# Low parts of weights, joined decays and first carries made by GpSimd in a fused attention, channel-mixing and gating kernel

## The edit

GpSimd takes over the low part of every weight chunk, and, for all super-units but the first, the first carry and all six joins of decays (2 to 64 positions), in one block at `W:s`. VectorE keeps these for super-unit 0, where all joins now come ahead of the first carry and the carry is cut into its r half and its k half, each waiting for its own load. The decays over 64 positions get a buffer of their own. The load of w for super-unit 0 is issued ahead of r and k. ORDER is another list; its beginning is shown.

```diff
     ORDER = """
-    F:0 W:0 L2:0 c:0 r:2 F:1 L1:0 k:2 L4:0 W:1 L8:0 v:0 i:0 c:1 L2:1 w:0 L1:1 F:2 d:2 L4:1 W:2 c:2 L16:0 r:3 c:3
-    L8:1 L2:2 c:4 L4:2 w:1 v:1 L16:1 L32:0 L8:2 w:2 w:3 c:5 T:0 k:3 d:3 L16:2 L32:1 L32:2 c:6 D:0 T:1 R:0 L1:2 c:7
+    F:0 r:2 W:0 F:1 c:0 L2:0 L1:0 k:2 W:1 i:0 L1:1 L4:0 d:2 L2:1 w:0 L8:0 v:0 c:1 L4:1 F:2 L16:0 c:2 r:3 L8:1 W:2
+    L2:2 w:1 w:2 c:3 c:4 L32:0 L4:2 c:5 v:1 L16:1 L8:2 k:3 L16:2 T:0 d:3 L32:1 c:6 T:1 D:0 c:7 c:8 L32:2 R:0 w:3 w:4
...
+        chunk_decay = sb("chunk_decay", [P, SUPERS, PH])
...
+            if m == CH:
+                return chunk_decay[0:RD, s % SUPERS, :]
...
-            load_rk(0)
             load_w(0)
+            load_rk(0)
             sp.dma_start(own_masks[:, :], mask_d).then_inc(mask_in, 16)
...
+            def join_decays(s):
+
+                pool.wait_ge(decay_in[home(s)], 16 * max(s - 1, 1))
+                need(pool, next_done[CH // 2], tenant(s))
+                need(pool, st_done, states_until(s - SUPERS, chunks_of(s - SUPERS)) if s >= SUPERS else 0)
+                for m in JOINS:
+                    if m > 2:
+                        pool.wait_ge(decay_done[m // 2], s)
+                    two = decays(s, m // 2).rearrange("p (n two) -> p n two", two=2)
+                    nc.gpsimd.tensor_tensor(decays(s, m), two[:, :, 0], two[:, :, 1], ALU.mult).then_inc(decay_done[m], 1)
+
+            def first_level_carry(s):
+
+                both = both_sides(s, 1)
+                pool.wait_ge(rk_in[landing(s)], loaded(s))
+                pool.wait_ge(plain_done, s + 1)
+                pool.wait_ge(decay_in[home(s)], 16 * max(s - 1, 1))
+                nc.gpsimd.tensor_tensor(both, both, decay_of_both(s, 1), ALU.mult).then_inc(next_done[1], 1)
+
+            def split_weight(n):
+
+                name, c0, cols, _ = chunks[n]
+                pool.wait_ge(w_hi, n + 1)
+                nc.gpsimd.tensor_tensor(wt[name][:, LO, c0:c0 + cols], raw(n),
+                                        wt[name][:, HI, c0:c0 + cols].bitcast(F32), ALU.subtract).then_inc(w_lo, 1)
+
             for kind, n, name in PROGRAM:
+                if kind == "weight":
+                    split_weight(n)
+                if kind == "att" and name == "W" and n:
+                    first_level_carry(n)
+                    join_decays(n)
                 if kind == "att" and name == "D" and n >= SUPERS:
                     states(n)
...
-            def split_weight(n):
-
-                name, c0, cols, _ = chunks[n]
-                dve.wait_ge(w_hi, n + 1)
-                nc.vector.tensor_tensor(wt[name][:, LO, c0:c0 + cols], raw(n),
-                                        wt[name][:, HI, c0:c0 + cols].bitcast(F32), ALU.subtract).then_inc(w_lo, 1)
-
-            def join_decays(s, m):
...
-                mul(decays(s, m), two[:, :, 0], two[:, :, 1]).then_inc(decay_done[m], 1)
+            def first_joins():
+
+                dve.wait_ge(decay_in[home(0)], 16)
+                for n, m in enumerate(JOINS):
...
+                    mul(decays(0, m), two[:, :, 0], two[:, :, 1]).then_inc(first_joined, 1)
+
+            def first_carry():
+
+                both, decay = both_sides(0, 1), decay_of_both(0, 1)
+                dve.wait_ge(first_r_in, 16)
+                dve.wait_ge(plain_done, 1)
+                mul(both[:, 0], both[:, 0], decay[:, 0]).then_inc(first_carried, 1)
+                dve.wait_ge(rk_in[landing(0)], 16)
+                mul(both[:, 1], both[:, 1], decay[:, 1]).then_inc(first_carried, 1)
...
                 elif name == "W":
-                    carry(s, 1)
-                    join_decays(s, 2)
-                    join_decays(s, 4)
+                    if s == 0:
+                        first_joins()
+                        first_carry()
...
                     carry(s, m)
-                    if 4 * m <= CH:
-                        join_decays(s, 4 * m)
```

More of the change, by code:

```diff
@@ L37 @@
 LEVELS = (1, 2, 4, 8, 16, 32)
+JOINS = LEVELS[1:] + (CH,)
 RING, ACC = 0, 2
@@ L58 @@
 ORDER = """
-    F:0 W:0 L2:0 c:0 r:2 F:1 L1:0 k:2 L4:0 W:1 L8:0 v:0 i:0 c:1 L2:1 w:0 L1:1 F:2 d:2 L4:1 W:2 c:2 L16:0 r:3 c:3
-    L8:1 L2:2 c:4 L4:2 w:1 v:1 L16:1 L32:0 L8:2 w:2 w:3 c:5 T:0 k:3 d:3 L16:2 L32:1 L32:2 c:6 D:0 T:1 R:0 L1:2 c:7
-    c:8 w:4 w:5 T:2 D:1 R:1 w:6 w:7 A:0 v:2 w:8 B:0 Z:0 A:1 c:9 F:3 B:1 Z:1 r:4 D:2 R:2 q:0 c:10 v:3 L1:3 P:0 A:2
-    k:4 W:3 w:9 w:10 B:2 Z:2 L2:3 P:1 L4:3 c:11 G1.0.0.0 G1.0.0.1 P:2 L8:3 c:13 U.0.0.0 L16:3 c:12 c:14 c:15
-    C1.0.0.0 w:11 w:12 w:13 w:14 C1.0.0.1 F:4 L32:3 C2.0.0.0 w:15 c:16 C1.0.0.2 W:4 c:17 C2.0.0.1 T:3 C1.0.0.3 L2:4
@@ L64 @@
[L64 to L93, removed]
@@ L94 @@
-    gate.3.1.1 C2.3.2.3 S.3.1.0 M.3.1.1 S.3.1.1 C1.3.2.5 C2.3.2.4 C2.3.2.5 X.3.2.0 tap.3.2.0 O.3.1.0 tap.3.2.1
-    O.3.1.1 tap.3.2.2 gate.3.2.0 tap.3.2.3 V.3.2.0 M.3.2.0 tap.3.2.4 gate.3.2.1 S.3.2.0 M.3.2.1 S.3.2.1 O.3.2.0
+    F:0 r:2 W:0 F:1 c:0 L2:0 L1:0 k:2 W:1 i:0 L1:1 L4:0 d:2 L2:1 w:0 L8:0 v:0 c:1 L4:1 F:2 L16:0 c:2 r:3 L8:1 W:2
+    L2:2 w:1 w:2 c:3 c:4 L32:0 L4:2 c:5 v:1 L16:1 L8:2 k:3 L16:2 T:0 d:3 L32:1 c:6 T:1 D:0 c:7 c:8 L32:2 R:0 w:3 w:4
+    v:2 w:5 D:1 L1:2 T:2 A:0 w:6 R:1 c:9 w:7 B:0 A:1 B:1 F:3 Z:0 c:10 w:8 L1:3 v:3 r:4 Z:1 P:0 D:2 R:2 k:4 P:1 W:3
@@ new lines @@
+    L2:3 w:9 A:2 B:2 c:11 Z:2 L4:3 w:10 c:13 G1.0.0.0 P:2 q:0 G1.0.0.1 L8:3 U.0.0.0 L16:3 c:12 C1.0.0.0 w:11 w:12
+    w:13 c:14 w:14 w:15 L32:3 C1.0.0.1 F:4 c:15 T:3 C2.0.0.0 c:16 C1.0.0.2 W:4 C2.0.0.1 C1.0.0.3 D:3 w:16 c:17 c:18
+    L2:4 C1.0.0.4 w:17 C2.0.0.2 C2.0.0.3 C2.0.0.4 L4:4 C1.0.0.5 L1:4 c:19 L8:4 w:18 C2.0.0.5 X.0.0.0 U.0.1.0 A:3
+    tap.0.0.0 tap.0.0.1 tap.0.0.2 w:19 L16:4 C1.0.1.0 C1.0.1.1 tap.0.0.3 B:3 C2.0.1.0 Z:3 V.0.0.0 gate.0.0.0 M.0.0.0
+    tap.0.0.4 gate.0.0.1 M.0.0.1 L32:4 S.0.0.0 C1.0.1.2 S.0.0.1 C2.0.1.1 O.0.0.0 F:5 C2.0.1.2 W:5 C1.0.1.3 T:4
@@ new lines @@
+    C1.0.1.4 D:4 L2:5 C1.0.1.5 C2.0.1.3 C2.0.1.4 C2.0.1.5 X.0.1.0 L4:5 L1:5 tap.0.1.0 U.0.2.0 L8:5 tap.0.1.1 A:4
+    C1.0.2.0 tap.0.1.2 C1.0.2.1 B:4 Z:4 tap.0.1.3 L16:5 gate.0.1.0 tap.0.1.4 gate.0.1.1 V.0.1.0 C2.0.2.0 C2.0.2.1
+    M.0.1.0 S.0.1.0 M.0.1.1 S.0.1.1 F:6 L32:5 O.0.1.0 T:5 C1.0.2.2 C1.0.2.3 W:6 L2:6 C2.0.2.2 C1.0.2.4 C2.0.2.3 D:5
+    L4:6 C1.0.2.5 C2.0.2.4 L8:6 A:5 C2.0.2.5 B:5 X.0.2.0 Z:5 L1:6 tap.0.2.0 tap.0.2.1 G1.1.0.0 tap.0.2.2 tap.0.2.3
+    gate.0.2.0 G1.1.0.1 V.0.2.0 M.0.2.0 tap.0.2.4 gate.0.2.1 M.0.2.1 S.0.2.0 U.1.0.0 S.0.2.1 L16:6 F:7 O.0.2.0 L1:7
@@ new lines @@
+    W:7 L32:6 C1.1.0.0 C1.1.0.1 C1.1.0.2 C2.1.0.0 C1.1.0.3 T:6 C2.1.0.1 C2.1.0.2 C2.1.0.3 D:6 L2:7 C1.1.0.4 C1.1.0.5
+    L4:7 C2.1.0.4 C2.1.0.5 X.1.0.0 tap.1.0.0 L8:7 U.1.1.0 L16:7 A:6 C1.1.1.0 tap.1.0.1 C1.1.1.1 tap.1.0.2 tap.1.0.3
+    gate.1.0.0 C2.1.1.0 V.1.0.0 B:6 tap.1.0.4 gate.1.0.1 M.1.0.0 Z:6 M.1.0.1 L32:7 C1.1.1.2 C2.1.1.1 F:8 C1.1.1.3
+    T:7 S.1.0.0 W:8 C2.1.1.2 C1.1.1.4 L2:8 S.1.0.1 D:7 C2.1.1.3 C2.1.1.4 C1.1.1.5 L1:8 L4:8 O.1.0.0 C2.1.1.5 X.1.1.0
+    U.1.2.0 L8:8 A:7 tap.1.1.0 tap.1.1.1 C1.1.2.0 B:7 tap.1.1.2 L16:8 C2.1.2.0 tap.1.1.3 C1.1.2.1 C1.1.2.2 Z:7
@@ new lines @@
+    gate.1.1.0 tap.1.1.4 gate.1.1.1 V.1.1.0 M.1.1.0 S.1.1.0 M.1.1.1 C2.1.2.1 S.1.1.1 C1.1.2.3 F:9 W:9 C2.1.2.2 L32:8
+    O.1.1.0 T:8 C2.1.2.3 L2:9 D:8 C1.1.2.4 L4:9 L1:9 C2.1.2.4 L8:9 C1.1.2.5 A:8 C2.1.2.5 X.1.2.0 B:8 Z:8 L16:9
+    tap.1.2.0 tap.1.2.1 G1.2.0.0 tap.1.2.2 tap.1.2.3 G1.2.0.1 V.1.2.0 gate.1.2.0 M.1.2.0 tap.1.2.4 gate.1.2.1
+    M.1.2.1 S.1.2.0 S.1.2.1 U.2.0.0 L32:9 F:10 W:10 O.1.2.0 T:9 C1.2.0.0 C1.2.0.1 C2.2.0.0 C1.2.0.2 C2.2.0.1
+    C1.2.0.3 L2:10 D:9 C2.2.0.2 C2.2.0.3 C1.2.0.4 C1.2.0.5 L4:10 C2.2.0.4 C2.2.0.5 X.2.0.0 tap.2.0.0 L1:10 L8:10
@@ new lines @@
+    U.2.1.0 tap.2.0.1 L16:10 A:9 C1.2.1.0 C1.2.1.1 tap.2.0.2 tap.2.0.3 gate.2.0.0 B:9 Z:9 L32:10 C1.2.1.2 C2.2.1.0
+    C2.2.1.1 F:11 tap.2.0.4 T:10 V.2.0.0 M.2.0.0 S.2.0.0 gate.2.0.1 C2.2.1.2 W:11 M.2.0.1 D:10 L2:11 C1.2.1.3
+    C1.2.1.4 C2.2.1.3 S.2.0.1 C2.2.1.4 C1.2.1.5 L4:11 L1:11 O.2.0.0 C2.2.1.5 X.2.1.0 U.2.2.0 L8:11 tap.2.1.0
+    tap.2.1.1 tap.2.1.2 gate.2.1.0 A:10 C1.2.2.0 L16:11 B:10 C1.2.2.1 C2.2.2.0 tap.2.1.3 C1.2.2.2 tap.2.1.4 Z:10
+    V.2.1.0 gate.2.1.1 C2.2.2.1 M.2.1.0 S.2.1.0 M.2.1.1 S.2.1.1 L32:11 O.2.1.0 T:11 C1.2.2.3 C2.2.2.2 D:11 C1.2.2.4
@@ new lines @@
+    C2.2.2.3 C1.2.2.5 A:11 C2.2.2.4 C2.2.2.5 X.2.2.0 B:11 Z:11 tap.2.2.0 tap.2.2.1 G1.3.0.0 tap.2.2.2 tap.2.2.3
+    G1.3.0.1 V.2.2.0 gate.2.2.0 M.2.2.0 tap.2.2.4 gate.2.2.1 M.2.2.1 S.2.2.0 U.3.0.0 C1.3.0.0 C1.3.0.1 C2.3.0.0
+    S.2.2.1 O.2.2.0 C2.3.0.1 C1.3.0.2 C1.3.0.3 C1.3.0.4 C1.3.0.5 C2.3.0.2 C2.3.0.3 U.3.1.0 C2.3.0.4 C2.3.0.5 X.3.0.0
+    tap.3.0.0 tap.3.0.1 C1.3.1.0 C1.3.1.1 tap.3.0.2 tap.3.0.3 C2.3.1.0 gate.3.0.0 tap.3.0.4 V.3.0.0 M.3.0.0 S.3.0.0
+    gate.3.0.1 C2.3.1.1 M.3.0.1 S.3.0.1 C1.3.1.2 C1.3.1.3 C2.3.1.2 C2.3.1.3 C1.3.1.4 C1.3.1.5 U.3.2.0 C2.3.1.4
@@ L96 @@
+    O.3.0.0 C2.3.1.5 X.3.1.0 C1.3.2.0 C1.3.2.1 C1.3.2.2 tap.3.1.0 tap.3.1.1 C2.3.2.0 C2.3.2.1 tap.3.1.2 C1.3.2.3
```

(70 more changed lines are left out.)

## What the kernel has to compute

```python
def _attn_ref(r, k, v, w, u):            # B, H, S, D = 4, 8, 768, 48
    for t in range(S):
        cur = np.einsum('bhd,bhe->bhde', u[None] * kt, vt)
        y[:, :, t] = np.einsum('bhd,bhde->bhe', rt, state + cur)
        state = wt[:, :, :, None] * state + np.einsum('bhd,bhe->bhde', kt, vt)
...
def _moe_ref(x, w_tok1, w_tok2, w_ch1, w_ch2):
    h = np.maximum(xt @ w_tok1, 0.0) @ w_tok2
    u = x + h.transpose(0, 2, 1)
    h2 = np.maximum(u @ w_ch1, 0.0) @ w_ch2
    return (u + h2).astype(np.float32)
...
def _moe2_ref(x, w_val, conv_w, w_out):  # conv over 5 rows, sigmoid gate
    return (gate * val @ w_out).astype(np.float32)
```

## Where the time went without the edit

| | |
|---|---|
| time, median of 3 runs | 620.12 us (620.11 to 621.2) |
| profiled execution, own time | 621.28 us, span 619.5 us |
| PE busy | 586.1 us (95%) |
| DVE busy | 399.0 us (64%) |
| ACT busy | 218.1 us (35%) |
| GpSimd (POOL) busy | 38.6 us (6%) |
| DMA | 35.19 MB, mean 57 GB/s |
| granted TensorE clock | 1.00 |

### One profiled run, no edit

One profiled execution on the slowest core, in us unless ns is written; L12 is line 12 of the kernel. 1 busy time (PEld: TensorE's weight loads), 2 busy tenths in 40 slices (PEclk: granted clock), 3 DMA queues, 4 the chain that ended last, 5 costly groups with the idle time before them and its releaser, 6 DMA issues.

```text
span 619.5 us, 22746 instructions
## 1 busy us (share of the span) xinstructions
PE 586.1 (95%) x10444; PEld 570.2 (92%) x10444; DVE 399.0 (64%) x672; ACT 218.1 (35%) x407; POOL 38.6 (6%) x67
## 2 busy tenths in 40 slices
PE   3868699999999999999999999999999999999997
PEld 3767589999999999999999999999999999999997
DVE  6987988784684684486667594496585282372266
ACT  4337617245225143223334133323332241131323
POOL 0000000200300200200200200110300200000000
PEclk9999999999999999999999999999999999999999
DMA  8624544112130130102112120103000000000001
GB/s 245 187 82 150 149 132 141 41 38 77 32 88 30 31 87 28 32 3 87 57 31 73 46 87 28 32 3 87 2 30 1 28 1 26 1 1 2 27 2 51
DMA packets 14864, 35.19 MB, mean 57 GB/s; under 512 B 1776, under 2 KB 8176, under 8 KB 14768
## 3 DMA queue, kind: packets, MB, share of 16 engines
q1 hardware_dynamic: 11184, 29.01, 16.0%
q10 hardware_dynamic: 3584, 4.72, 2.2%
HBM read 29.01 MB, written 4.72 MB: 54 GB/s over the span
## 4 chain that ended last, share of the span: by engine, by line
PE 89%; DVE 5%; issue 3%; DMA 2%; ACT 1%; SPq 0%; DVEq 0%; ACTq 0%
PE ps L873 89%; DMA w<-in_w_dram 2%; DVE rk L664 1%; DVE gate_last L836 1%; DVE st L738 0%; ACT rk L513 0%; DVE ch L670 0%; DVE at L721 0%; DVE tok L670 0%; ACT ch L513 0%; DVE wp L664 0%; ACT fk L513 0%; DVE x_last L779 0%; DVE xs L761 0%; SPq L414 0%
## 5 line engine op out<-in xcount | busy, mean ns | idle before, releaser
L873 PE MATMUL ps<-hid,ch 128*128 128x256 f32 x1296 | 163.2, 282 | 0.0
L873 PEld LDWEIGHTS ps<-hid,ch 128*128 128x128 f32 x1296 | 156.5, 188 | 0.7
L873 PE MATMUL ps<-us,ch 128*128 128x256 f32 x1188 | 149.6, 282 | 0.5 <-ACT us L513 0.5
L873 PEld LDWEIGHTS ps<-us,ch 128*128 128x128 f32 x1188 | 143.0, 188 | 1.6 <-DVE us L795 0.7
L773 DVE SCALAR_TENSOR_TENSOR hid<-ps,hid 128x512 fp32r<-128x512 f32 x72 | 49.7, 690 | 131.7 <-ACT hid L608 131.7
L608 ACT ACTIVATE hid<-ps 128x512 fp32r<-128x512 f32 x72 | 43.0, 597 | 169.8 <-PE ps L873 169.6
L873 PE MATMUL ps<-rk 48*64 48x32 f32 (+1 forms) x2240 | 48.4, 243 | 18.6 <-DVE rk L664 15.0
L873 PEld LDWEIGHTS ps<-rk 48*64 48x64 f32 (+1 forms) x2240 | 44.6, 162 | 22.4 <-issue 20.7
L836 DVE SCALAR_TENSOR_TENSOR gate<-xf,cw,gate 128x256 f32<-128x256 f32 x132 | 57.0, 479 | 1.8 <-ACT gate L587 1.0
L664 DVE TENSOR_TENSOR rk<-rk,wp 112x1024 f32<-112x1024 f32 x35 | 43.2, 1234 | 8.4 <-PE ps L873 8.3
L873 PE MATMUL ps<-x2s,val 128*128 128x256 f32 x297 | 37.6, 283 | 0.0
(11 more groups left out here) (94 smaller groups left out, 636.9 us busy)
## 6 DMA issues: line engine op xcount, KB each, us to landing
rk<-in_rk_dram SPq DMA_DIRECT2D x14, 448.0 KB, 5.4
w<-in_w_dram SPq DMA_DIRECT2D x12, 448.0 KB, 4.1
vs<-in_v_dram SPq DMA_DIRECT2D x12, 384.0 KB, 5.7
raw_ch<-in_moe_w_ch_dram SPq DMA_DIRECT2D x12, 384.0 KB, 3.9
rk_next<-in_rk_dram SPq DMA_DIRECT2D x10, 448.0 KB, 5.3
out_dram<-gate ACTq DMA_DIRECT2D x22, 192.0 KB, 1.9
raw_tok<-in_moe_w_tok_dram SPq DMA_DIRECT2D x4, 384.0 KB, 5.5
raw_val<-in_moe_w_val_dram SPq DMA_DIRECT2D x1, 384.0 KB, 3.2
```

Source lines behind the costliest of these rows:

```text
L873: return nc.tensor.matmul(out, lhsT, rhs, start=start, stop=stop, skip_group_check=True, **kw)
```

## Timing with the edit

The kernel now needs 2.5% more time.

The changed kernel takes 637.75 us (median of 4 runs, 634.86 to 639.62) against 620.66 us: a ratio of 1.0254, interval 1.0204 to 1.0304, so about 16 us slower by the ratio (17 us between the medians) where 10 us less were forecast. The profiled execution took 639.24 us, span 637.4 us.

The account below looks back on a forecast made before the run. TensorE bounds the kernel from 93 us; before that, its 27.4 us idle bound any gain. Half of 20 us minus 2 us for slower carries, plus 2 us at the start: 620.1 - 10 = 610 us, range 604 to 616.5.

Parts of the forecast that it names:

- The first 93 us are where the time is decided, and nothing taken off VectorE shortens the rest: From 93 us TensorE is busy 370.3 of 372 us; before, VectorE is fullest and 27.4 us of TensorE idle bound any gain.
- Some 20 us leave VectorE: First 93 us: 11 low parts (10.1 us), joins of three super-units (6 us) and three first carries (3.7 us) leave VectorE.
- the case of a loss: GpSimd's serial block at super-units 1 and 2 delays L2 and token products, both engines slow in memory: 624 us; slower 0.08.
- Half of it, less 2 us for slower carries, is gained: First 93 us: half of the 20 us taken off VectorE, minus 2 us for slower carries, counts as gain.
- GpSimd's slower carries cost 2 us; an earlier w for super-unit 2 wins 1 to 2 us: Early chain: GpSimd's longer carries cost 2 us; super-unit 2's carry, which waited until 28.49 us, can win 1 to 2 us.
- GpSimd needs at most 3.1 ns an element: First 93 us: bounds of 2.4 us per low part, 3.2 us per carry, 3.2 us per super-unit's joins; 45 us in all.
- The start wins 1 us: Until the first carry ends at 9.67 us: w not landing last, joins ahead, half a carry after k win about 1 us.

## Review

### Why the prediction was wrong

**The main cause.** The work given to GpSimd held up the work that VectorE kept: in the changed kernel 12 state updates took 6.96 us beside GpSimd instead of 2.24 us, and a carry 3.41 us instead of 1.23 us. The changed kernel is 2.54% slower, about 15.8 us. Of these, 9.9 us stay when the other parts of the change are undone (the small buffer moved behind the rest, 4.2 us, and the old start, 1.6 us by the ratios): ratio 1.0160, interval 1.0131 to 1.0188. They belong to the moved work with its list, which can't be told apart into two sums, since they act on each other. The mechanism that the runs show for it is that GpSimd's operations that read SBUF stop VectorE's operations that read two SBUF tensors. Operations of GpSimd that nothing early waited for, added to the kernel before, made it slower by 1.47% (9 us) alone: 16 state updates of VectorE took 9.60 us instead of 2.96 us, and TensorE waited 7.58 us for them. That the exclusion makes up the whole 9.9 us is not shown: the added operations were other GpSimd work at somewhat other times, and with buffer and start undone TensorE waited 1.1 us for a carry of GpSimd itself.

**Point by point.**

- *The first 93 us are where the time is decided, and nothing taken off VectorE shortens the rest.* The place was right for the gain, but the forecast took the rest as safe from loss too. With the moved work under the old list, TensorE waited 6.0 us behind 93 us for GpSimd's carries of 2.8 us (8.5 us in all). With buffer and start undone, ScalarE's first relu for the dense layers (`h` of the first batch) came 6.4 us later than in the kernel before (91.15 us against 84.78 us), and between this stage of the first batch and that of the last another 3.9 us were lost.
- *Some 20 us leave VectorE.* They did leave: 11 low parts, the joins and the first carries of three super-units. But VectorE's busy time in the stretch fell by 8.9 us only, from 75.9 to 67.0 us: the 15 carries and 40 state updates that both kernels have there took 15.2 us more (25.6 and 15.3 us instead of 18.3 and 7.4 us). This is the step that failed. Work on another engine was counted as free for VectorE; that both engines slow each other stood only in the case of a loss, with 624 us and a chance of 8%, and the kernel took 13.8 us more than that.
- *Half of it, less 2 us for slower carries, is gained.* Under the new list the move gains, by 11.5 us: with all moved work put back on VectorE the kernel took 649.3 us against 637.8 us. But under the old list the same move cost 17.5 us (646.8 against 629.3 us), and the new list without the move cost 20 us (649.3 against 629.3 us). The forecast treated the list as neutral. The pair of list and move had to be judged together, and the pair loses. Why the new list costs so much without the move was seen only in part: TensorE's waits for VectorE's carries were 34.2 us in all, against 17.2 us under the old list.
- *GpSimd's slower carries cost 2 us; an earlier w for super-unit 2 wins 1 to 2 us.* GpSimd's first carries of super-units 1 and 2 ended at 16.52 and 26.82 us, where VectorE's had ended at 18.91 and 29.72 us. They came earlier, not later; what they gained was lost again in the carries of VectorE beside them (3.41 and 3.85 us instead of 1.2 us).
- *GpSimd needs at most 3.1 ns an element.* In the first 93 us this held for a carry of 1024 columns (2.8 to 2.9 us, bound 3.2 us) and for the means of the low parts of 768 (1.8 and 2.2 us, bound 2.4 us). The joins of a super-unit (bound 3.2 us) took 4.0, 7.1 and 3.1 us: the 7.1 us fell beside VectorE's carries, the 3.1 us did not, so GpSimd is held up as well. All of GpSimd's work in the stretch, 43.2 us, came near the 45 us of the forecast; the larger price was paid on VectorE.
- *The start wins 1 us.* It lost 2.3 us: the first matmul started at 12.14 us against 9.81 us. The old start had w land last, but r and k were needed earlier still, by ScalarE's copy ahead of the carry. With w in front r was in at about 8.2 us, where both had been in by 6.75 us, and the new wait for r put ScalarE's table load of 1.28 us behind it. Undone in the changed kernel with the buffer at the end it gave back 2.5 us in the medians (633.8 to 631.4 us), though the intervals of the two ratios overlap (1.0168 to 1.0204, 1.0131 to 1.0188). The old list with new start and small buffer lost 1.30%, 8.1 us; the buffer alone costs 3.3 us, which leaves about 5 us for the start there. Why it weighs more under that list was not tried.
- *Not in the forecast: the new buffer of 192 bytes.* It moves every tensor allocated behind it. In the kernel before, an unused buffer of the same size at the same place cost 0.53% (interval 0.33 to 0.74), 3.3 us; putting it behind all others in the changed kernel gave back 4.2 us. It acts in the stretch where TensorE is nearly always busy: 54 products with the `ch` weights took 6.73 to 6.75 us instead of 6.58 to 6.60 us, and all that read `hid` or `us` 317.7 us instead of 312.8 us in the kernel with the unused buffer.

**The clock.** A later and more broken start of TensorE's work also kept its products slow for longer. In the changed kernel the granted clock was 0.52 to 0.74 in the stretches from 20 to 100 us, so part of the time at the lower of its two levels (1.2 GHz instead of 2.4 GHz). The kernel before was slow at first as well, whatever its record reads, but not from 60 us on: its 32 products of `vs` with `at` took 0.65 us at 60.56 us, and those of the changed kernel 1.10 us at 66.50 us. And 12 products of `xs` with `tok` took 4.21 us at 91.13 us, against 2.35 us in the kernel before at 83.43 us:

```profile
20.00:40.00 20.00, 13.72 (x506) 13.21 (x510) 19.54 (x16) 7.08 (x13) 16.78 (x13) 0.52 0.48 147
...
80.00:100.00 20.00, 17.95 (x420) 16.58 (x414) 14.71 (x23) 4.83 (x8) 5.27 (x7) 0.74 0.40 115
```

```profile
91.13 4.21 PE L926 MATMUL ps<-xs,tok 128*128 128x384 f32 x12 [0.32 <-DVE xs L816]
```

The clock had been at the upper level (1.00) from 60 to 64 us; then TensorE stood still for 5.69 us, waiting for what follows the stretched state updates, and from 68 to 76 us the clock was 0.50. Before the last fall came a wait of 1.58 us for the state updates. The Trainium skill, "TensorE: Matmul & The Clock Gate", section "HAM oscillation — how this bites in real kernels", says that gaps between short bursts of products can bring the lower clock back; the trace agrees. So each wait that the stretched operations of VectorE make can cost more than its own length: PE's busy time for the same 10444 instructions rose from 586.1 to 596.6 us, 3.3 us of it in the products of `xs` with `tok` (30.0 against 26.7 us). Another 5.9 us are in the products with `ch` (165.9 + 152.8 against 163.2 + 149.6 us), but most of these come from the place of the buffer and not from the clock: with the buffer behind all others they took 163.3 + 150.3 us. How much of the 15.8 us the clock is by itself was not separated.

**What stays open.** How the 9.9 us divide between the exclusion, GpSimd's own length, the clock and the order of work; what makes the new list so dear without the move; whether GpSimd operations that write but don't read SBUF would leave VectorE alone, which was not tried; and why 192 bytes slow only the products with `ch`.

### What to carry to other kernels

Before moving elementwise work from VectorE to GpSimd, look at what VectorE will run at that time: short operations on two SBUF tensors in a dependent chain lose most (16 updates of 0.26 us became 9.6 us), while the copies out of PSUM kept their 943 ns. An order of work can fit one split of the work over engines and not another, so the two are to be judged together: here each of the two alone cost 17 to 20 us, both together 8.5 us (629.3 to 637.8 us). Allocate a new small buffer behind the large operands, and look at the first copy's table load when a wait is added ahead of it.
